# Attention and two feed-forward blocks: another grouping of the seven block products between them

### Which function is being tuned?

```python
def _attn_ref(q, k, v, n_global, n_local):            # q, k, v: [2, 8, 768, 64]; n_global = 8, n_local = 96
   scores = scale * np.matmul(q, k.transpose(0, 1, 3, 2))
   is_global = pos[None, :] < int(n_global)
   is_local = (rel >= 0) & (rel < int(n_local))
   bias = -slopes[:, None, None] * dist[None, :, :]
   scores = np.where(is_global | is_local, scores + bias[None], -1000000000.0)
   a = softmax(scores)
   return np.matmul(a, v)

def _moe_ref(x, w_in, w_out, g_ln):                   # 1536 tokens, 512 -> 1024 -> 512
   h = x @ w_in
   solu = h * softmax(h)
   ln = (solu - mean(solu)) / np.sqrt(var(solu) + 1e-06) * g_ln
   return ln @ w_out

def _moe2_ref(x, w_in, w_out):                        # 512 -> 2048 -> 512
   h = x @ w_in
   g = h * (1.0 / (1.0 + np.exp(-h)))
   return g @ w_out

out = _moe2_ref(_moe_ref(heads_to_columns(_attn_ref(q, k, v)), ...), ...)
```

### What does the change do?

The seven products of u @ w_out are taken in another order (the first, third and second block sums early, the last two products late), and the sums that they need are formed otherwise. On u, per group, one sum (T1) on VectorE and three on GpSimd become two on VectorE (T2, T1) and two on GpSimd (T3, T4). On x of the first group, four sums on GpSimd become three on VectorE, since the block T3 now comes straight out of the products; the sum that completed the corner block on GpSimd goes for both groups. The first product, project(0), moves from behind the tile loop into its last step; GpSimd's first block sum moves into step 9. project(12) and project(13) move behind the first two and the first four products of the second block. On VectorE a copy of turned probabilities moves ahead of the third mask of each step. A one-element Silu on ScalarE loads its table early. Buffers are laid out anew for this, some waits are split, and the DMA queue is as it was. The diff, cut to its core (blank lines are left out):

```diff
...
-    PROJECT = ((A11, B11), (S4, B22), (A12, B21), (S2, T2), (S3, T3), (S1, T1), (A22, T4))
+    PROJECT = ((A11, B11), (S3, T3), (S2, T2), (S4, B22), (A12, B21), (S1, T1), (A22, T4))
+    def wa_low(b, slot):
+        return raw_lo[b][:, slot, :] if slot < S1 else sums_lo[b][:, slot - S1, :]
+    def wp_at(slot):
+        return [w_slot for w_slot, _ in PROJECT].index(slot)
...
-        return {B11: (0, 0), T1: (0, 0), T3: (0, 1), B21: (1, 0), T4: (1, 0), B22: (1, 1), T2: (1, 1)}[slot]
+        return {B11: (0, 0), T2: (0, 0), T3: (0, 1), B21: (1, 0), T4: (1, 0), B22: (1, 1), T1: (1, 1)}[slot]
...
-                    to, plus, minus, op = w_block(S4), w_block(A12), w_block(S2), ALU.subtract
+                    to, plus, minus, op = w_block(S4), w_block(S2), w_block(A12), ALU.subtract
...
-            def mix_u(g, slot):
...
-            def complete_corner(g):
...
-            def mix_first_x(slot):
...
+            def mix_third_u(g):
+                for r in range(2):
+                    pool.wait_ge(u_copied[r], GROUP_TILES * (g + 1))
+                b12 = u_block(g, T3)
+                nc.gpsimd.tensor_tensor(b12, u_block(g, B22), b12, ALU.subtract).then_inc(u_third_mixed, 1)
+            def mix_fourth_u(g):
+                pool.wait_ge(u_second_mixed, g + 1)
+                pool.wait_ge(slot_done, 7 * g + 5)
+                b21 = u_block(g, B21)
+                nc.gpsimd.tensor_tensor(b21, b21, u_block(g, T2), ALU.subtract).then_inc(u_fourth_mixed, 1)
...
+                elif i == 9:
+                    mix_third_u(0)
...
-            mix_u(0, T3)
             rstd(T - 2)
             norm_u(T - 2)
-            mix_u(0, T2)
             rstd(T - 1)
             norm_u(T - 1)
-            mix_u(0, T4)
-            complete_corner(0)
-            mix_u(1, T3)
-            mix_first_x(T1)
-            mix_u(1, T2)
-            mix_first_x(T3)
-            mix_first_x(T2)
-            mix_first_x(T4)
-            mix_u(1, T4)
+            mix_fourth_u(0)
             sum_weights(0)
-            complete_corner(1)
+            mix_third_u(1)
+            mix_fourth_u(1)
...
-                elif n > 1:
+                elif i in (2, 3):
+                    pe.wait_ge(project_kept, kept_count(g, {2: "part", 3: "seventh"}[i]))
+                if i > 2 or n > 6:
                     before_g, before = (n - 2) // 7, (n - 2) % 7
-                    if before < 2:
-                        pe.wait_ge(project_kept, kept_count(before_g, ("part", "corner")[before]))
-                    else:
-                        pe.wait_ge(project_mixed, project_mix_count(before_g, (11, "u2", "u3", "u4", 21)[before - 2]))
+                    if before > 0:
+                        pe.wait_ge(project_mixed, project_mix_count(before_g, ("sum", "u3", "third", 11, 22, 21)[before - 1]))
...
+                if i == TILES - 1:
+                    project(0)
...
-            project(0)
+            project(1)
             for k in range(KD):
                 hidden(T - 1, k)
             turn_u(T - 2, 0)
             turn_u(T - 2, 1)
-            project(1)
             project(2)
             project(3)
             turn_u(T - 1, 0)
             turn_u(T - 1, 1)
-            for n in range(4, 7 * GROUPS):
+            for n in range(4, 12):
                 project(n)
-            for n in (1, 6, 2, 7, 5, 4, 3):
-                product(0, n)
+            product(0, 1)
+            product(0, 6)
+            project(12)
+            product(0, 2)
+            product(0, 7)
+            project(13)
+            product(0, 5)
+            product(0, 4)
+            product(0, 3)
...
-            def keep_project(g):
...
-            def keep_corner(g):
...
...
+            def keep_project(g, what):
+                at, to = {"part": (0, kept_part), "seventh": (1, kept_seventh)}[what]
+                act.wait_ge(project_done, 7 * g + at + 1)
+                if g > 0:
+                    act.wait_ge(project_mixed, project_mix_count(g - 1, {"part": 11, "seventh": "third"}[what]))
+                nc.scalar.activation(to[:, :, :], project_ps[(7 * g + at) % 2], ACT.Copy).then_inc(project_kept, 1)
+            def load_silu():
+                nc.scalar.activation(wait_mark[:, 7:8], st(C_POW), ACT.Silu)
...
-                    act.wait_ge(slot_done, 7 * GROUPS)
+                    act.wait_ge(slot_done, 7 + 3)
+                    act.wait_ge(u_first_mixed, GROUPS)
+                    act.wait_ge(u_fourth_mixed, GROUPS)
...
-                if j == 0:
-                    act.wait_ge(project_done, 7 * GROUPS)
+                if j < 2:
+                    act.wait_ge(project_done, 12 if j == 0 else 7 * GROUPS)
...
+            def mix_second_u(g):
+                dve.wait_ge(slot_done, 7 * g + 1)
+                dve.wait_ge(u_third_mixed, g + 1)
+                b11 = u_block(g, B11)
+                nc.vector.tensor_tensor(b11, u_block(g, T3), b11, ALU.add).then_inc(u_second_mixed, 1)
             def mix_first_u(g):
-                dve.wait_ge(slot_done, 7 * g + 1)
-                dve.wait_ge(u_copied[0], GROUP_TILES * (g + 1))
-                b11, b12 = u_block(g, B11), u_block(g, T3)
-                nc.vector.tensor_tensor(b11, b12, b11, ALU.subtract).then_inc(u_first_mixed, 1)
+                dve.wait_ge(slot_done, 7 * g + 4)
+                dve.wait_ge(u_second_mixed, g + 1)
+                b22 = u_block(g, B22)
+                nc.vector.tensor_tensor(b22, b22, u_block(g, T2), ALU.subtract).then_inc(u_first_mixed, 1)
             def mix_project(g, what):
...
+                at, to, kept = {"sum": (1, kept_sum[:, :, :], kept_part), "u3": (2, kept_sum[:, :, :], kept_sum),
+                                "third": (3, x_block(g, T3), kept_seventh), 11: (4, x_block(g, B11), kept_part),
+                                22: (5, x_block(g, B22), kept_sum), 21: (6, x_block(g, B21), kept_sum)}[what]
                 dve.wait_ge(project_done, 7 * g + at + 1)
...
+                if what == "sum":
+                    dve.wait_ge(project_kept, kept_count(g, "seventh"))
+                elif what in ("u3", 22):
+                    dve.wait_ge(project_mixed, project_mix_count(g, {"u3": "sum", 22: "u3"}[what]))
+                nc.vector.tensor_tensor(to, project_ps[(7 * g + at) % 2], kept[:, :, :], ALU.add).then_inc(project_mixed, 1)
...
+                copy_probs_t(i, 1)
                 mask(i + 1, 2)
-                copy_probs_t(i, 1)
...
-                elif i == TILES - 1:
-                    slot_low(0)
                 copy_probs_t(i, 3)
                 reciprocals(i + 1, 1)
-                if i == TILES - 1:
-                    mix_first_u(0)
                 hidden_max(i - 1)
+                if i == TILES - 2:
+                    slot_low(0)
...
+            def mix_x(g, slot):
+                if slot == T2:
+                    dve.wait_ge(x_set_done, x_set_count(g, B11))
+                    dve.wait_ge(project_mixed, project_mix_count(g, "third"))
+                    to, one, other, op = x_block(g, T2), x_block(g, B11), x_block(g, T3), ALU.add
                 else:
-                    dve.wait_ge(x_mixed, x_mixed_count(T2))
-                    to, plus, minus = b21, b21, b22
-                nc.vector.tensor_tensor(to, plus, minus, ALU.subtract).then_inc(x_mixed, 1)
+                    dve.wait_ge(x_set_done, x_set_count(g, {T1: B22, T4: B21}[slot]))
+                    dve.wait_ge(x_mixed, x_mixed_count(g, T2))
+                    to, one, other, op = x_block(g, slot), x_block(g, slot), x_block(g, T2), ALU.subtract
+                nc.vector.tensor_tensor(to, one, other, op).then_inc(x_mixed, 1)
...
+            mix_second_u(0)
             hidden_solu(T - 2)
             x_low(T - 1)
             hidden_mean(T - 2)
             slot_low(1)
             slot_low(2)
+            slot_low(3)
+            mix_project(0, "sum")
+            mix_first_u(0)
             hidden_max(T - 1)
+            slot_low(4)
             hidden_solu(T - 1)
             hidden_mean(T - 1)
-            slot_low(3)
-            slot_low(4)
+            mix_project(0, "u3")
+            slot_low(5)
+            mix_project(0, "third")
+            slot_low(6)
             mix_project(0, 11)
-            slot_low(5)
-            mix_project(0, "u2")
-            slot_low(6)
-            mix_project(0, "u3")
             slot_low(7)
-            mix_first_u(1)
+            mix_second_u(1)
             mix_project(0, 22)
-            mix_project(0, "u4")
-            x_set_low(0, B11)
             slot_low(8)
             mix_project(0, 21)
+            x_set_low(0, T3)
+            slot_low(9)
+            x_set_low(0, B11)
+            slot_low(10)
+            mix_first_u(1)
+            mix_project(1, "sum")
             x_set_low(0, B22)
-            slot_low(9)
+            mix_x(0, T2)
+            slot_low(11)
+            mix_x(0, T1)
+            mix_project(1, "u3")
             x_set_low(0, B21)
```

(103 more changed lines are left out.)

137 lines of the change are left out of this document (32 added, 105 removed).

### What does the profiler show before the change?

One profiled execution on the slowest core, in us unless ns is written; L12 is line 12 of the kernel. 1 busy time (PEld: TensorE's weight loads), 2 busy tenths in 40 slices (PEclk: granted clock), 3 DMA queues, 4 the chain that ended last, 5 costly groups with the idle time before them and its releaser, 6 DMA issues.

```text
span 498.2 us, 7903 instructions
## 1 busy us (share of the span) xinstructions
PE 470.0 (94%) x2758; PEld 409.1 (82%) x2758; DVE 328.4 (66%) x702; ACT 274.5 (55%) x574; POOL 239.1 (48%) x302
## 2 busy tenths in 40 slices
PE   7999989999998999868789999999999999999997
PEld 5677767777777999858778999888999899998896
DVE  6876647777656678999876675656655556455642
ACT  5986678876675565253555444564445544445422
POOL 6434687975444760997644224442244422443200
PEclk9999999999999999999999999999999999999999
DMA  8993233333110020000421022211216112220003
GB/s 243 272 293 105 79 96 71 92 95 98 40 40 1 0 86 2 0 0 1 168 86 56 30 84 86 85 28 58 86 64 234 28 58 84 86 84 1 0 1 126
DMA packets 14936, 39.19 MB, mean 79 GB/s; under 512 B 1872, under 2 KB 1872, under 8 KB 14896
## 3 DMA queue, kind: packets, MB, share of 16 engines
q1 hardware_dynamic: 14736, 38.31, 24.3%
q10 hardware_dynamic: 160, 0.37, 0.3%
HBM read 35.53 MB, written 3.15 MB: 78 GB/s over the span
## 4 chain that ended last, share of the span: by engine, by line
PE 70%; DVE 10%; issue 9%; ACT 4%; POOL 4%; DMA 2%; SPq 0%; DVEq 0%; POOLq 0%; ACTq 0%
PE hidden_ps L1122 22%; PE odd_ps L1145 9%; PE side_ps L1145 9%; PE even_ps L1145 9%; PE hidden_ps L969 9%; PE odd_ps L952 4%; PE odd_ps L922 3%; POOL u_f L773 2%; PE side_ps L981 2%; PE even_ps L1005 2%; DVE solu L1676 2%; ACT probs L1213 1%; DVE logits L1560 1%; DVE u_slot_lo L1598 1%; PE even_ps L911 1%
## 5 line engine op out<-in xcount | busy, mean ns | idle before, releaser
L862 POOL TENSOR_TENSOR wo_lo<-w_raw,wo_hi 128x512 fp32r<-128x512 f32 x32 | 42.4, 1346 | 142.1 <-ACT wo_hi L1402 142.1
L1414 ACT ACTIVATE act_hi<-mix_c 128x384 fp32r<-128x384 f32 x64 | 33.6, 526 | 98.0 <-DVE mix_c L1791 97.6
L660 POOL TENSOR_SCALAR probs<-probs,exp_inv 128x232 f32<-128x232 f32 x88 | 45.5, 534 | 25.6 <-DVE exp_inv L1573 23.6
L1213 ACT ACTIVATE probs<-logits,low_logit 128x232 f32<-128x232 f32 x96 | 45.7, 477 | 5.5 <-DVE low_logit L1560 2.8
L1791 DVE TENSOR_TENSOR mix_u<-hidden_ps,mix_p 128x384 f32<-128x384 f32 x16 | 8.9, 557 | 52.8 <-PE hidden_ps L1122 52.8
L969 PE MATMUL hidden_ps<-w_in_hi,x_hi 128*128 128x512 f32 x96 | 41.6, 433 | 1.6 <-DVE x_lo L1666 1.6
L1796 DVE TENSOR_TENSOR act_lo<-mix_c,act_hi 128x384 fp32r<-128x384 f32 x64 | 37.6, 589 | 7.6 <-ACT mix_c L1415 6.8
L969 PE MATMUL hidden_ps<-w_in_hi,x_lo 128*128 128x512 f32 x96 | 37.9, 395 | 0.0
L969 PE MATMUL hidden_ps<-w_in_lo,x_hi 128*128 128x512 f32 x96 | 37.7, 393 | 0.0
L1598 DVE TENSOR_TENSOR u_slot_lo<-u_f,u_slot_hi 128x1536 fp32r<-128x1536 f32 x14 | 34.1, 2440 | 4.3 <-ACT u_slot_hi L1279 4.3
L922 PE MATMUL odd_ps<-identity,probs 128*116 128x128 f32 x192 | 29.3, 275 | 6.3 <-DVE probs_t L1585 5.4
(11 more groups left out here) (210 smaller groups left out, 1467.2 us busy)
## 6 DMA issues: line engine op xcount, KB each, us to landing
w_raw<-w SPq DMA_DIRECT2D x16, 1024.0 KB, 4.9
v_sb<-v_win SPq DMA_DIRECT2D x12, 448.0 KB
k_raw<-k_t SPq DMA_DIRECT2D x23, 232.0 KB, 3.8
out<-out_sb SPq DMA_DIRECT2D x12, 256.0 KB, 2.0
q_raw<-q_t SPq DMA_DIRECT2D x23, 128.0 KB, 3.6
w_in_raw<-w_in SPq DMA_DIRECT2D x4, 512.0 KB, 8.2
w_out_f<-w_out SPq DMA_DIRECT2D x4, 512.0 KB, 7.8
k_raw<-k_t ACTq DMA_DIRECT2D x1, 232.0 KB, 3.4
```

Of the source, the lines that this page charges most:

```text
L660: last = nc.gpsimd.tensor_scalar(probs[p][:, e, :], probs[p][:, e, :], exp_inv[:, p, e:e + 1], 0.0, ALU.mult, ALU.add)
L862: nc.gpsimd.tensor_tensor(wo_lo[j % 2][:, c, :], w2_raw[j % 2][:, c, BANK:2 * BANK], wo_hi[j % 2][:, c, :].bitcast(F32), ALU.subtract).the ...
L1213: last = nc.scalar.activation(probs[p][:, e, :], logits[b][:, e, :], ACT.Exp, scale=-1.0, bias=low_logit[:, b, e:e + 1], accum_out=exp_sum ...
L1414: nc.scalar.activation(act_hi[c][:, :], mix_c[c][:, :], ACT.Silu)
```

### How fast was the old version?

| what | value |
|---|---|
| median of 3 runs | 501.9 us (500.43 to 503.59) |
| the profiled execution | 500.33 us, span 498.2 us |
| TensorE (PE) busy | 470.0 us, 94% of the span |
| VectorE (DVE) busy | 328.4 us, 66% |
| ScalarE (ACT) busy | 274.5 us, 55% |
| GpSimd (POOL) busy | 239.1 us, 48% |
| granted TensorE clock | 1.00 throughout |
| chain that ended last, by engine | PE 70%, DVE 10%, ACT 4%, POOL 4%, DMA 2%, issue 9% |

### What was expected?

The prediction saw a TensorE stream fed by VectorE, with 12.8 us of idle TensorE from 205 to 256 us. Gains of 5 + 2 + 1 + 1 = 9 us off 501.9 gave 493.0 us, between 488.5 and 498.5.

### Faster or slower?

The kernel now needs 1.2% more time.

The changed kernel takes 508.05 us (median of 4, 507.11 to 508.67) against 502.11 us before: a ratio of 1.0118, interval 1.0081 to 1.0154. It is slower by 1.2%, where 1.8% faster was forecast. The profiled execution is one of the four, 507.11 us with a span of 505.3 us; the granted TensorE clock is 0.98 as a mean over the span, and 0.973 to 0.980 in the four. In the profiled execution before (500.33 us) it was 1.00; most of the other executions of that kernel on record have 0.989 to 0.997.

The account below looks back on a forecast made before the run.

Parts of the forecast that it names:

- the term for 240 to 256 us: Second block's products: projects 12 and 13 among them fill waits for mixes and table work; 1.5 to 2 us won.
- VectorE's relief: 205 to 240 us: fewer GpSimd sums give VectorE 12 us back, 5.6 net; 5 of TensorE's 8.3 us idle won.
- The way to slower: Step 9's sum, later third mask and VectorE's longer queue delay scores and product 6: 507 us; slower by over 1%: 0.04.
- Project 0 inside the last tile: Last tile step: the early product fills part of the idle there, about 1 us won.
- The copy ahead of the third mask: Tile steps: copying earlier attacks TensorE's 5.4 us of waits on turned probabilities; 1 us counted as won.
- a fixed share of its length: VectorE's 1536-column split loses 1.65 us under a 3.41 us GpSimd sum; 24.8 us less sums give back about 12.

### Why was the prediction wrong?

**What made the kernel slower.** The changed kernel loads the second weight pair (1 MB) where the old one did, behind product 13 of the first projection, but product 13 itself now runs behind four products of the second block, which used to cover that load. The load started at 239.15 us before and at 245.64 us after, and ScalarE stood still for it for 3.25 us before and 14.25 us after. With only this load started earlier, when the weights under its buffer have been used, the kernel took 497.95 us instead of 508.05: 10.1 us, more than the whole loss of 5.9 us.

**The step that failed** is the term for 240 to 256 us: "3 to 4 us of idle stay: 1.5 to 2 us won", where 4.5 us had stood before. Measured were 8.3 us of idle TensorE. The forecast saw that the load stays behind product 13 and takes 4.8 us, but it did not follow the queues. ScalarE's split of that pair stands ahead of the first Silu of the step, VectorE's split behind that Silu stands ahead of the mixes, so the step's own last product waited for a load that it does not use: 8.59 us of idle TensorE in one piece. With both splits moved behind all of the step and the load left late the kernel took 504.73 us, so 3.3 us were queue order and the rest came only with the earlier load. Moved only part of the way, ahead of the step's last Silu and mix, they won nothing (509.26 us): the gap went to the next product that waited for that mix.

**The clock was left out of the sum.** In the profiled execution before, the granted clock was 1.00 in every stretch and TensorE's gaps in this part were at most 3.0 us. The changed kernel has four gaps of 2.5 to 8.6 us there, and behind each the matmuls came 0.32 us apart for a while instead of 0.17, half clock. With the four gaps filled by matmuls whose results nobody reads, and no wait of the real work taken away, the kernel took 501.66 us instead of 508.05: 6.4 us were the clock's. The old kernel does not keep a full clock in every execution either (0.989 to 0.997 as a mean in most, against 0.973 to 0.980), so not all of the 6.4 us need be part of the loss of 5.9 us. The clock's 6.4 us overlap with the load's 10.1 us, since the largest gap is one of the four. The Trainium skill, "TensorE: Matmul & The Clock Gate", Part 1, describes a gate with two levels, 1.2 and 2.4 GHz, opened by activity; the two spacings in this trace agree with that.

**VectorE's relief was real, and in the given order of the queues TensorE idled more, not less.** Forecast were 12 us given back by fewer GpSimd sums, 5.6 net of VectorE's new sums, and 5 of the 8.3 us of idle TensorE from 205 to 240 us. That idle time fell to 4.3 us, but 7.1 us of new idle time stand from 160 to 205 us, so this term failed too. The old kernel's splits and the changed one's, from 160 to 256 us:

```profile
L1598 DVE TENSOR_TENSOR u_slot_lo<-u_f,u_slot_hi 128x1536 fp32r<-128x1536 f32 x13 | 32.3, 2494 | 4.3 <-ACT u_slot_hi L1279 4.3
```

```profile
L1580 DVE TENSOR_TENSOR u_slot_lo<-u_f,u_slot_hi 128x1536 fp32r<-128x1536 f32 x13 | 26.5, 2048 | 5.3 <-ACT u_slot_hi L1264 5.3
```

The first line is of the kernel before, the second of the changed one: the split fell from 2494 to 2048 ns in the mean, 5.8 us over 13, and GpSimd's busy time in the stretch from 66.4 to 31.2 us. But an engine's queue is in order, and the new order put waits ahead of ready work. The split for project 1 stood behind work of the last tile (gap 4.2 us), a mix stood behind a block sum that waited for GpSimd, which did weight sums first (2.5 us), and product 6 of the second block stood ahead of product 12 (3.2 us). With the early load, the GpSimd sum moved ahead took 2.5 us off and the split moved ahead 1.4 us; all of these orders changed together, product 12 ahead of product 6 with them, gave 489.47 us, 8.5 us less than the early load alone, and TensorE's waits from 160 to 262 us fell from 19.9 to 6.6 us. How much of that is owed to the new sums is not shown, since the old grouping was not run with its queues reordered.

**The way to slower came out near the number, by luck.** The forecast had named 507 us for it, with a chance of 0.04, through late scores, from a block sum in the tile loop and a later mask, and a late product 6. Up to 160 us the changed kernel was ahead, so the scores held nothing up; the gap before product 6 was 3.2 us. The largest part, the load, was not in it.

**Project 0 inside the last tile was a gain**, as forecast (1 us). With the early load and project 0 put back behind the loop the kernel took 500.16 us against 497.95, 2.2 us more, though the gap before project 1 vanished: waits of 1.6, 2.6 and 3.7 us came elsewhere.

**The copy ahead of the third mask was mis-sized.** The forecast counted 1 us of the 5.4 us that TensorE waited for turned probabilities. That edit alone in the old kernel gave 497.07 us, 4.9 us less than 501.97, and the wait fell to 0.5 us; undone in the changed kernel it cost 4.5 us. In that loop the later masks cost nothing that shows, so nearly the whole wait came back.

**What stays open.** The regrouping was not run without the other parts, because its buffers and sums hang together. The nearest pair, both with the copy and the early load, is 495.82 us with the old grouping and 496.78 us with the new one, products 12 and 13 ahead in both. The new one also had project 0 in the loop, worth 2.2 us, so the regrouping in its given queue order seems to have cost about as much as it saved or more; this is a difference of runs, not one edit. Nor was the early Silu table or the block sum in step 9 run alone, so their share is not known.

### What carries over to other kernels?

When a consumer is moved later, look for every transfer whose start hangs on it, and follow each engine's queue past the instruction that waits for that transfer: what stands behind it waits too, whether it uses the data or not. Relieving an engine pays only where its queue has ready work first, so a regrouping and a new queue order belong together, and should be timed together. Idle TensorE time in long gaps cost more here than its length, since the clock was low behind them; and a wait that recurs in every turn of a loop (nine times 0.6 us) can be worth more than a restructuring of the stage behind it.

### What did the hardware show that was not expected?

The clock does not follow a gap's length alone, and it can fall after TensorE has started again. Behind a gap of 3.02 us the kernel before stayed at 1.00; with only the copy moved, the same gap of 3.02 us before the same product was followed by half clock from about 216.1 to 219.6 us. And behind a gap of 2.38 us in the tile loop (before 73.2 and 74.4 us) the changed kernel had 1.00 from 70 to 80 us and the same kernel with the early load 0.83, though the two do not differ up to there. The first two lines are of the old kernel with the copy moved:

```profile
214.83 0.41 PE L1005 MATMUL even_ps<-u_slot_hi,wp_hi 128*128 128x384 f32 x1 [3.02 <-DVE u_slot_lo L1598]
...
216.42 0.52 PE L1005 MATMUL even_ps<-u_slot_hi,wp_lo 128*128 128x384 f32 x1
```

Behind the same gap of 2.04 us the clock had already fallen at the first matmul in one kernel, and fell 0.7 us later in the next:

```profile
165.06 0.69 PE L983 MATMUL odd_ps<-u_slot_hi,wp_hi 128*128 128x384 f32 x1 [2.04 <-DVE x_lo L1643]
```

```profile
164.91 0.45 PE L983 MATMUL odd_ps<-u_slot_hi,wp_hi 128*128 128x384 f32 x1 [2.04 <-DVE x_lo L1643]
165.20 0.34 PE L983 MATMUL odd_ps<-u_slot_lo,wp_hi 128*128 128x384 f32 x1
...
165.61 0.52 PE L983 MATMUL odd_ps<-u_slot_hi,wp_hi 128*128 128x384 f32 x1
```

The first line is of the kernel with the early load and the split moved ahead, the other three of the fastest kernel, whose matmuls stay 0.32 us apart up to 168.8 us. So the first matmul behind a gap does not tell whether the clock falls. A single profile shows what the clock did in that execution, and only the timed runs show what it costs.

GpSimd and VectorE take turns rather than share. In the changed kernel a GpSimd sum runs from 220.17 to 224.26 us; two operations of the same 768 columns on VectorE meanwhile:

```profile
220.81 0.95 DVE L1608 TENSOR_TENSOR kept_sum<-odd_ps,kept_sum 128x768 f32<-128x768 f32 x1
221.68 3.40 DVE L1710 TENSOR_TENSOR own_x_lo<-x_f,own_x_hi 128x768 fp32r<-128x768 f32 x1
```

The one that reads one input from PSUM takes its usual 0.95 us; the one with two inputs in SBUF ends 0.8 us behind GpSimd's end, 3.40 us instead of 0.95. The GpSimd sum itself began while VectorE was at a sum of two inputs in SBUF, and took 4.09 us where the same sum for the other group took 3.50 us, from 186.65 us. The Trainium skill, "SBUF — State Buffer", section "SBUF: two separate sides", says that the pair of ports is an exclusive lock against a VectorE operation with two SBUF inputs; the trace agrees. So what a GpSimd sum costs VectorE depends on which operation meets it, and is not a fixed share of its length, as the forecast had taken it.
